# Small indirect transfers of gate and token number, in one run each or in fives between weight-form jobs

## The chip, the cores and the metric

One core of a Trainium2 chip runs the kernel. The metric is device time in microseconds (us), median of several executions. Five engines take part, each with its own instruction stream: TensorE (PE in the profile, PEld for its weight loads), VectorE (DVE), ScalarE (ACT), GpSimd (POOL) and SyncE (SP). They are tied together by semaphores written out by hand: an instruction that waits holds up everything behind it on its own engine, and nothing else.

## The reference

Attention over packed tokens, then a mixture of experts with one expert per token, then a dense layer pair. The parts that matter here:

```
x = attention(q, k, v, p)            # 4608 rows of 512
expert_idx = argmax(logits);  gate = softmax(logits)[expert_idx]
for e in 0..7:
    h = relu(x[mask] @ w1[e])        # 512 -> 1024
    out[mask] = gate * (h @ w2[e])   # 1024 -> 512
h = out @ w_in                       # 512 -> 2048
y = (h * sigmoid(h)) @ w_out         # 2048 -> 512
```

## The kernel before

**Attention** (to about 197 us of the span) writes each token's row to a slot of `x_rows` in device memory, by expert. The slots are computed on the chip, so these writes are indirect transfers from POOL, five to a batch (L1949).

**Experts** (about 200 to 846 us). 43 tiles of 128 slots, in the order of the experts. For a tile PE runs `up` (24 matmuls of 512 columns, each f32 product split into three), turns the next x, then runs `down` of the tile before and turns h. All tiles but the ends run in a loop (`pe.Fori`). `expert(t)` reads the tile's expert from a table on the chip, and `up` waits for that expert's weights chunk by chunk (`w_done`). With these inputs expert 0 has 9 tiles, experts 1 and 2 one each, expert 3 has 14, expert 4 and expert 5 have five each, and 6 and 7 share the last eight. This is read from where the conversions below are let go.

**Weight conversion.** `weights` has two slots, so expert e shares a slot with e-2. `convert(load, ...)` on ACT handles the eight chunks of an expert: wait for the chunk in `stage`, cast it (L1106), start the load of the chunk three ahead (L365, `to_stage`). `lo_chunk` on POOL (L1933) subtracts and raises `w_done`. Through `slot_free` the first half waits until the last `up` of expert load-2 has run, and the second half until its last `down`.

**Weight forms.** The dense layers use seven forms of each block of `w_in` and `w_out`: sums and differences, 16 jobs in all. A job is: ACT issues two loads of 256 KB into a buffer `fm` (`raw_in_buffer`, L1147 and L1149), POOL makes four sums in it (`sums_in` L1966 to L1971, `sums_out` L1977 to L1982), ACT writes 896 KB out (`forms_out`, L1155). There are two buffers. The jobs are needed only after the experts.

**Gate and token number.** Each token's pair (gate, number), 8 bytes, goes from `aux_all` to its slot in `aux_rows` with 40 indirect transfers of up to 128 pairs (L1960), and comes back in slot order into `aux_c` with 36 (L1992). They are needed only after the experts as well.

**The order on POOL** is the order in which its code is written: `lo_chunk` of expert 1; the 40 transfers of L1960; expert 2 and four jobs of `w_in`; expert 3 and four more; the 36 transfers of L1992; expert 4 and four jobs of `w_out`; expert 5 and four more; experts 6 and 7. ACT has the same order with `convert` and `make_forms(mat, i0)`, and issues none of the transfers of L1960 and L1992.

Of the kernel before, what the change touches and what calls it, by code (L numbers as in the profile page):

```python
# [35 lines left out]
B, H, S, D = 8, 8, 576, 64  # L36
NPK = 32
DM = H * D
E, F, F2 = 8, 1024, 2048
N = B * S  # L40
HALF = S // 2
TPB = -(-S // P)
TOK = [min(P, S - k * P) for k in range(TPB)]
# [11 lines left out]
NCH = 8  # L55
# [4 lines left out]
NPR = F2 // P // 2  # L60
NSB = N // HW
SLOT = 2 * 7 * HW * 4
NROWT = N // P
# [56 lines left out]
def attention_moe_mlp(nc, qT, kT, vM, vT, pD, emb, tau, w1, w2, w_in, w_out, cst, out):  # L120
    with ExitStack() as ctx:
# [38 lines left out]
        aux_all = a.put("aux_all", [P, B * TPB, 2], F32)  # L160
# [3 lines left out]
        slot_u = a.put("slot_u", [P, B * TPB], U32)  # L164
# [34 lines left out]
        m = bs.behind()  # L199
# [35 lines left out]
        aux_rows_d = nc.dram_tensor("aux_rows", (NROW, 2), F32, kind="Internal").ap()  # L235
# [3 lines left out]
        def sem(name):  # L239
            return ctx.enter_context(nc.semaphore(name))  # L240
# [39 lines left out]
        gstep0, gaps_done, spread_done, pstep, place_done = (  # L280
            sem("gstep0"), sem("gaps_done"), sem("spread_done"), sem("pstep"), sem("place_done"))
        root_done, gstep, gexp_in, gexp_done, gate_done = (
            sem("root_done"), sem("gstep"), sem("gexp_in"), sem("gexp_done"), sem("gate_done"))
        aux_zeroed, lane_done, aux_set, aux_out, aux_in, tok_done = (
            sem("aux_zeroed"), sem("lane_done"), sem("aux_set"), sem("aux_out"), sem("aux_in"), sem("tok_done"))
# [64 lines left out]
        def expert_chunk(e, i):  # L350

            if isinstance(e, int):
                v1, v2 = w1[e].rearrange("(c p) f -> p c f", p=P), w2[e].rearrange("(c p) n -> p c n", p=P)
            else:
                v1 = w1[bass.ds(e, 1)].rearrange("o (c p) f -> p (o c) f", p=P)
                v2 = w2[bass.ds(e, 1)].rearrange("o (c p) n -> p (o c) n", p=P)
            return v1[:, i:i + 1, :] if i < KD else v2[:, 2 * (i - KD):2 * (i - KD) + 2, :]
# [602 lines left out]
        def _(act):  # L960
# [138 lines left out]
            def hi_chunk(load, slot, i, ahead):  # L1099

                act.wait_ge(w_in_stage[i % NST], 16 * (2 * (load - 1) + i // NST + 1))
                if isinstance(slot, int):
                    w = weights[:, slot, 0, i * CH:(i + 1) * CH]
                else:
                    w = weights[:, bass.ds(slot, 1), 0, i * CH:(i + 1) * CH].rearrange("p o w -> p (o w)")
                act.copy(w, stage[:, i % NST, :]).then_inc(hi_done, 1)  # L1106
                if ahead is not None:
                    act.wait_ge(w_done, NCH * load + i)
                    to_stage(act, i + NST - 1, ahead)
# [10 lines left out]
            def convert(load, slot, after):  # L1120

                for i in range(NCH):
                    if not (isinstance(load, int) and load < 2):
                        slot_free(load, i)
                    j = i + NST - 1
                    hi_chunk(load, slot, i, expert_chunk(load, j) if j < NCH else after and after(j - NCH))


            act.wait_ge(s1_done, 2 * B)
# [8 lines left out]
            def raw_in_buffer(mat, i):  # L1138

                n, uses = i % 2, mat * NPR // 2 + i // 2  # L1140
                if uses:
                    act.wait_ge(fm_dma[n], 48 * uses)
                for h in range(2):
                    lo = (NPR * (1 - h) + i) * P
                    to = fm[n][:, 2 * h:2 * h + 2, :]
                    if mat:
                        act.dma_start(to.rearrange("p f k -> p (f k)"), w_out[lo:lo + P, :]).then_inc(fm_dma[n], 16)  # L1147
                    else:
                        act.dma_start(to.rearrange("p f (c k) -> p (f c) k", c=2),  # L1149
                                      w_in.rearrange("(c p) f -> p c f", p=P)[:, :, lo:lo + P]).then_inc(fm_dma[n], 16)  # L1150

            def forms_out(mat, i):

                act.wait_ge(fm_sum, NPR * mat + i + 1)
                act.dma_start(w_forms_d[mat, i], fm[i % 2]).then_inc(fm_dma[i % 2], 16)  # L1155

            def make_forms(mat, i0):

                raw_in_buffer(mat, i0)
                raw_in_buffer(mat, i0 + 1)  # L1160
                forms_out(mat, i0)
                raw_in_buffer(mat, i0 + 2)
                forms_out(mat, i0 + 1)
                raw_in_buffer(mat, i0 + 3)
                forms_out(mat, i0 + 2)
                forms_out(mat, i0 + 3)

            act.wait_ge(place_done, 1)
            for par in range(2):
                act.wait_ge(scat[par], 16 * TPB * (B // 2))  # L1170
            for load in range(2, E - 2):
                convert(load, load % 2, lambda i: expert_chunk(load + 1, i))
                make_forms(load // 4, load % 2 * 4)
            convert(E - 2, 0, lambda i: expert_chunk(E - 1, i))
            convert(E - 1, 1, None)

            def hi_w(idx, i):

# [746 lines left out]
        def _(pool):  # L1925
            def lo_chunk(load, slot, i):

                pool.wait_ge(hi_done, NCH * (load - 1) + i + 1)
                if isinstance(slot, int):
                    w = weights[:, slot, :, i * CH:(i + 1) * CH]  # L1930
                else:
                    w = weights[:, bass.ds(slot, 1), :, i * CH:(i + 1) * CH].rearrange("p o a w -> p (o a) w")
                pool.tensor_tensor(w[:, 1, :], stage[:, i % NST, :], w[:, 0, :].bitcast(F32), ALU.subtract).then_inc(w_done, 1)  # L1933
# [6 lines left out]
            for b in range(B):  # L1940
                for k in range(TPB):
# [6 lines left out]
                    n, m = TPB * b + k, TOK[k]  # L1948
# [3 lines left out]
                lo_chunk(1, 1, i)  # L1952


            pool.wait_ge(aux_zeroed, 16)
            pool.wait_ge(aux_set, 1)
            pool.wait_ge(gate_done, 1)
            for n in range(B * TPB):
                m = TOK[n % TPB]
                pool.indirect_dma_start(out=aux_rows_d, out_offset=bass.IndirectOffsetOnAxis(ap=slot_u[0:m, n:n + 1], axis=0),  # L1960
                                        in_=aux_all[0:m, n, :], in_offset=None).then_inc(aux_out, 16)
            def sums_in(i):

                n, to = i % 2, fm[i % 2]
                pool.wait_ge(fm_dma[n], 48 * (i // 2) + 32)
                pool.tensor_tensor(to[:, 4], to[:, 0], to[:, 1], ALU.add).then_inc(fm_step, 1)  # L1966
                pool.wait_ge(fm_step, 2 * i + 1)
                pool.tensor_tensor(to[:, 0], to[:, 2], to[:, 0], ALU.subtract)
                pool.tensor_tensor(to[:, 5], to[:, 4], to[:, 2], ALU.subtract).then_inc(fm_step, 1)
                pool.wait_ge(fm_step, 2 * i + 2)  # L1970
                pool.tensor_tensor(to[:, 6], to[:, 3], to[:, 5], ALU.subtract).then_inc(fm_sum, 1)  # L1971

            def sums_out(k):

                n, to, idx = k % 2, fm[k % 2], NPR + k
                pool.wait_ge(fm_dma[n], 48 * (idx // 2) + 32)
                pool.tensor_tensor(to[:, 4], to[:, 3], to[:, 2], ALU.subtract).then_inc(fm_step, 1)  # L1977
                pool.wait_ge(fm_step, 2 * idx + 1)
                pool.tensor_tensor(to[:, 3], to[:, 1], to[:, 3], ALU.subtract)
                pool.tensor_tensor(to[:, 5], to[:, 1], to[:, 4], ALU.subtract).then_inc(fm_step, 1)  # L1980
                pool.wait_ge(fm_step, 2 * idx + 2)
                pool.tensor_tensor(to[:, 6], to[:, 0], to[:, 5], ALU.subtract).then_inc(fm_sum, 1)  # L1982

            for load in range(2, 4):
                for i in range(NCH):
                    lo_chunk(load, load % 2, i)
                for i in range(4):
                    sums_in(4 * (load % 2) + i)
            pool.wait_ge(place_done, 1)
            pool.wait_ge(aux_out, 16 * B * TPB)  # L1990
            for n in range(NROWT):
                pool.indirect_dma_start(out=aux_c[:, n, :], out_offset=None, in_=aux_rows_d,  # L1992
                                        in_offset=bass.IndirectOffsetOnAxis(ap=slotc_u[:, n:n + 1], axis=0),
                                        ).then_inc(aux_in, 16)
            for load in range(4, 6):
                for i in range(NCH):
                    lo_chunk(load, load % 2, i)
                for k in range(4):
                    sums_out(4 * (load % 2) + k)
            for load in range(6, E):  # L2000
                for i in range(NCH):
                    lo_chunk(load, load % 2, i)


            def lo_w(idx, i):
# [112 lines left out]
```

## Time and profile before

| | |
|---|---|
| median of 3 runs | 1633.24 us (1632.58 to 1637.59) |
| the profiled execution | 1627.93 us, span 1626.1 us |
| mean granted TensorE clock | 0.953 |
| PE busy | 1469.1 us (90%) |
| POOL busy | 522.5 us (32%), ACT 501.9 us (31%), DVE 1019.9 us (63%) |
| DMA packets | 141769, 232.74 MB |

All stretches below are in us from the start of the span. In a timeline, merged instructions of one line stand as one row: start, busy time, engine, line, operation, tiles, count, and in brackets the idle time before it and what ended it. "issue" is idle time in which the engine waited for nothing that the profile shows; "remote" is a release for which no source on this core was found.

### The profile page before, as it was taken

The numbers are of one execution on the slowest core, as the hardware profiler recorded it, in microseconds if no ns is written. First come the engines' busy times: TensorE is split into PE (matmuls) and PEld (weight loads), VectorE is DVE, ScalarE is ACT, GpSimd is POOL, SyncE is SP. The second block draws the span as 40 slices with busy tenths as digits, with TensorE's granted clock in tenths as the row PEclk, the third lists the DMA queues.
The fourth block names the chain that finished last, engine by engine and source line by source line (L and its number), as shares of the span: only waits on it lengthen the run. The fifth ranks groups of instructions, "written<-read, shape, count | busy, mean of one in ns | idle before, by whom it ended". The sixth has DMA issues, their size and how long they took to land. (4 is left out here: it accounts for less than half of the span.)

```text
span 1626.1 us, 28719 instructions
## 1 busy us (share of the span) xinstructions
PE 1469.1 (90%) x10092; PEld 1326.2 (82%) x10093; DVE 1019.9 (63%) x1569; ACT 501.9 (31%) x796; POOL 522.5 (32%) x428
## 2 busy tenths in 40 slices
PE   8988882993938999999998999999998999999996
PEld 5777571882826888888878999999997999999995
DVE  4877650441404444444468888888899777777773
ACT  3666410011101001101044444444455333333330
POOL 0122466036676005416065333333325211111110
PEclk8999995997968999999999999999999999999998
DMA  7865450137707116524153444444477333333330
GB/s 281 314 258 203 146 169 1 45 110 239 250 15 241 68 44 204 189 79 148 49 194 95 131 127 125 124 126 119 124 222 225 130 130 129 129 129 129 129 129 26
DMA packets 141769, 232.74 MB, mean 143 GB/s; under 512 B 11528, under 2 KB 94856, under 8 KB 134160
## 3 DMA queue, kind: packets, MB, share of 16 engines
q1 hardware_dynamic: 104272, 146.42, 27.2%
q10 hardware_dynamic: 26304, 57.20, 10.1%
q0 software_dynamic: 11136, 28.40, 5.2%
q8 instruction: 31, 0.51, 0.1%
q14 instruction: 26, 0.21, 0.0%
HBM read 144.86 MB, written 87.12 MB: 143 GB/s over the span
## 5 line engine op out<-in xcount | busy, mean ns | idle before, releaser
L794 PE MATMUL ps<-wf,xf 128*128 128x256 f32 x3024 | 365.2, 284 | 10.2 <-DVE xf L1808 7.3
L794 PE MATMUL ps<-xf,wf 128*128 128x256 f32 x3024 | 374.1, 285 | 0.4 <-ACT cb L1236 0.3
L794 PEld LDWEIGHTS ps<-wf,xf 128*128 128x128 f32 x3024 | 364.6, 193 | 10.8 <-DVE xf L1808 7.5
L794 PEld LDWEIGHTS ps<-xf,wf 128*128 128x128 f32 x3024 | 367.9, 193 | 0.8 <-ACT cb L1236 0.8
L794 PE MATMUL ps<-weights,xT 128*128 (+1 forms) x1032 | 252.3, 398 | 46.7 <-POOL weights L1933 27.5
L794 PE MATMUL ps<-weights,hT 128*128 (+1 forms) x1032 | 256.1, 403 | 39.2 <-issue 30.7
L794 PEld LDWEIGHTS ps<-weights,hT 128*128 128x128 f32 x1032 | 195.5, 193 | 85.8 <-issue 46.1
L794 PEld LDWEIGHTS ps<-weights,xT 128*128 128x128 f32 x1032 | 192.9, 190 | 88.6 <-issue 50.0
L1106 ACT CAST weights<-stage 128x1024 fp32r<-128x1024 f32 x56 | 57.7, 1051 | 499.3 <-PE ps L794 344.6
L1933 POOL TENSOR_TENSOR weights<-stage,weights 128x1024 fp32r<-128x1024 f32 x56 | 132.2, 2395 | 229.1 <-ACT weights L1106 229.1
L2017 POOL TENSOR_TENSOR h<-h,sg 128x512 f32<-128x512 f32 x72 | 103.4, 1437 | 211.4 <-ACT sg L1250 211.2
L1661 DVE TENSOR_SCALAR h_sb<-ps 128x1024 f32<-128x1024 f32 x43 | 52.7, 1225 | 184.4 <-PE ps L794 149.8
L2035 POOL DMA_INDIRECT out<-o_sb,tok_u x36 | 39.2, 1090 | 311.2 <-DVE o_sb L1854 293.0
L1667 DVE COPY y_sb<-ps 128x512 f32<-128x512 f32 x43 | 29.8, 693 | 162.9 <-PE ps L794 134.9
L1224 ACT CAST xf<-raw 128x1536 fp32r<-128x1536 f32 x36 | 53.3, 1480 | 184.6 <-PE ps L794 183.6
L1772 DVE TENSOR_TENSOR h<-h,sg 128x512 f32<-128x512 f32 x72 | 97.9, 1360 | 0.1
L1243 ACT ACTIVATE sg<-h 128x512 f32<-128x512 f32 x72 | 45.5, 632 | 152.2 <-DVE h L1760 152.2
L1808 DVE TENSOR_TENSOR xf<-xf_f,xf 128x2048 fp32r<-128x2048 f32 x36 | 83.6, 2323 | 10.5 <-ACT xf L1229 10.5
L1949 POOL DMA_INDIRECT x_rows<-x_row,slot_u x40 | 38.4, 960 | 156.6 <-DVE slot_u L1469 147.2
L1229 ACT CAST xf<-xf_f 128x2048 fp32r<-128x2048 f32 x36 | 68.8, 1912 | 43.1 <-DVE xf_f L1793 43.1
L2009 POOL TENSOR_TENSOR wf<-wf_f,wf 128x512 fp32r<-128x512 f32 (+1 forms) x40 | 52.9, 1359 | 69.4 <-ACT wf L1180 69.4
L1674 DVE CAST hT<-ps 128x1024 fp32r<-128x1024 f32 x43 | 52.6, 1224 | 33.0 <-remote 28.6
(212 smaller groups left out, 1750.1 us busy)
## 6 DMA issues: line engine op xcount, KB each, us to landing
g_rows<-h SPq DMA_DIRECT2D x144, 256.0 KB, 2.7
raw<-g_rows SPq DMA_DIRECT2D x36, 1024.0 KB, 5.0
stage<-w ACTq DMA_DIRECT2D x53, 512.0 KB, 4.0
w_forms<-fm ACTq DMA_DIRECT2D x16, 896.0 KB, 4.3
x_in<-x_rows SPq DMA_DIRECT2D x43, 256.0 KB
y_rows<-y_sb SPq DMA_DIRECT2D x43, 256.0 KB
wf_f<-w_forms SPq DMA_DIRECT2D x12, 896.0 KB, 5.8
q_sb<-qT SPq DMA_DIRECT2D x8, 1152.0 KB
```

The source lines that it names most:

```text
L794: mm = pe.matmul(o, left(a_), right(b_), start=first and n == 0, stop=last and n == 2)
L1106: act.copy(w, stage[:, i % NST, :]).then_inc(hi_done, 1)
L1224: act.copy(gf[c][:, 0, 0:3, :], raw[c][:, 1:4, :]).then_inc(g_hi, 1)
L1229: act.copy(gf[c][:, 0, 3:7, :], gf_f[c][:, 1, 3:7, :]).then_inc(g_hi, 1)
L1243: act.activation(sg23, h23[i % 2], ACT.Sigmoid).then_inc(sig23_done, 1)
L1661: dve.tensor_scalar(h_sb, ps[:, 0:2, :].rearrange("p n k -> p (n k)"), 0.0, None, ALU.max).then_inc(relu_done, 1)
L1674: dve.tensor_copy(hi, src).then_inc(hT_hi, 1)
L1772: dve.tensor_tensor(h23[i % 2], h23[i % 2], sg23, ALU.mult).then_inc(g23_done, 1)
L1808: dve.tensor_tensor(gf[c][:, 1, 3:7], gf_f[c][:, 1, 3:7], gf[c][:, 0, 3:7].bitcast(F32), ALU.subtract).then_inc(g_lo, 1)
L1933: pool.tensor_tensor(w[:, 1, :], stage[:, i % NST, :], w[:, 0, :].bitcast(F32), ALU.subtract).then_inc(w_done, 1)
L2009: lo = pool.tensor_tensor(wf[i][:, 1, f0:f1], wf_f[i][:, 1, f0:f1], wf[i][:, 0, f0:f1].bitcast(F32), ALU.subtract)
L2017: pool.tensor_tensor(h, h, sg01, ALU.mult).then_inc(g01_done, 1)
```

## The change

The work is the same, in another order on POOL and ACT. After expert 1's conversion, POOL alternates five transfers of L1960 with one job of `w_in`, eight times; ACT serves all eight jobs at once. Then experts 2, 3 and 4 are converted with nothing between them. Then POOL alternates four or five transfers of L1992 with one job of `w_out`, eight times, and experts 5, 6 and 7 follow. The order of the jobs' loads and writes on ACT keeps its pattern, over eight jobs instead of four. SP, PE and DVE are not edited.

```diff
-            for load in range(2, E - 2):
-                convert(load, load % 2, lambda i: expert_chunk(load + 1, i))
-                make_forms(load // 4, load % 2 * 4)
-            convert(E - 2, 0, lambda i: expert_chunk(E - 1, i))
-            convert(E - 1, 1, None)
+            make_forms(0)
+            for load in range(2, E):
+                convert(load, load % 2, lambda i: expert_chunk(load + 1, i) if load + 1 < E else None)
+                if load == 4:
+                    make_forms(1)
...
-            for n in range(B * TPB):
-                m = TOK[n % TPB]
-                pool.indirect_dma_start(out=aux_rows_d, ...).then_inc(aux_out, 16)
...
-            for load in range(2, 4):
-                for i in range(NCH):
-                    lo_chunk(load, load % 2, i)
-                for i in range(4):
-                    sums_in(4 * (load % 2) + i)
-            pool.wait_ge(place_done, 1)
-            pool.wait_ge(aux_out, 16 * B * TPB)
-            for n in range(NROWT):
-                pool.indirect_dma_start(out=aux_c[:, n, :], ...).then_inc(aux_in, 16)
-            for load in range(4, 6):
-                for i in range(NCH):
-                    lo_chunk(load, load % 2, i)
-                for k in range(4):
-                    sums_out(4 * (load % 2) + k)
...
+            for i in range(NPR):
+                for n in range(i * TPB, (i + 1) * TPB):
+                    aux_to_slots(n)
+                sums_in(i)
+            for load in range(2, 5):
+                load_lo(load)
+            pool.wait_ge(place_done, 1)
+            pool.wait_ge(aux_out, 16 * B * TPB)
+            for k in range(NPR):
+                for n in range(k * NROWT // NPR, (k + 1) * NROWT // NPR):
+                    aux_in_order(n)
+                sums_out(k)
+            for load in range(5, E):
+                load_lo(load)
```

`NPR` is 8, `TPB` 5, `NROWT` 36. `aux_to_slots(n)` issues the transfer of L1960, `aux_in_order(n)` that of L1992, and `load_lo(load)` the eight `lo_chunk` of an expert.

## Rows read from the trace of the kernel before

**Rows 1.** Waits of TensorE: line waited for, us in total, times, longest.
```profile
PE ps L794 <- issue: 48.7, 25, 9.0
```

**Rows 2.** Timeline of TensorE: `up` of two neighbouring tiles at the normal pace.
```profile
761.95 5.73 PE L794 MATMUL ps<-weights,xT 128*128 x24
...
774.25 5.73 PE L794 MATMUL ps<-weights,xT 128*128 x24
```

**Rows 3.** Timeline of TensorE: `up` of two neighbouring tiles, first slow stretch between.
```profile
236.12 5.71 PE L794 MATMUL ps<-weights,xT 128*128 x24
...
287.86 5.73 PE L794 MATMUL ps<-weights,xT 128*128 x24
```

**Rows 4.** Timeline of TensorE: the same around the second slow stretch.
```profile
452.40 3.24 PE L794 MATMUL ps<-weights,xT 128*128 x13
...
503.14 5.72 PE L794 MATMUL ps<-weights,xT 128*128 x24
```

**Rows 5.** Timeline of TensorE: `up` of tiles 10, 11 and 12.
```profile
361.62 5.73 PE L794 MATMUL ps<-weights,xT 128*128 x24
...
399.90 4.36 PE L794 MATMUL ps<-weights,xT 128*128 x12 [25.75 <-POOL weights L1933]
...
414.97 5.70 PE L794 MATMUL ps<-weights,xT 128*128 x24
```

**Rows 6.** The small transfers: ns least/median/most, first and last start in us.
```profile
L1960 POOL DMA_INDIRECT aux_rows<-aux_all,slot_u x40: 899/962/992, 227.8 to 276.8; - x40
L1992 POOL DMA_INDIRECT aux_c<-aux_rows,slotc_u x36: 943/947/987, 441.8 to 485.7; - x36
```

**Rows 7.** Timeline of all engines inside the first slow stretch: one load, one matmul.
```profile
265.07 0.28 PEld L794 LDWEIGHTS ps<-weights,hT 128*128 128x128 f32 x1 [2.50 <-issue]
...
266.47 0.59 PE L794 MATMUL ps<-weights,hT 128*128 x1 [2.21 <-issue]
```

**Rows 8.** Timeline of VectorE: the releases at the end of both slow stretches.
```profile
284.08 1.22 DVE L1661 TENSOR_SCALAR h_sb<-ps 128x1024 f32<-128x1024 f32 x1 [31.22 <-remote]
...
492.47 1.23 DVE L1674 CAST hT<-ps 128x1024 fp32r<-128x1024 f32 x1 [15.34 <-remote]
```

**Rows 9.** Windows: length, busy of PE, PEld, DVE, ACT, POOL, PEclk, DMA share, GB/s.
```profile
228.00:240.00 12.00, 12.00 (x60) 10.01 (x59) 3.21 (x4) 0.00 (x0) 9.26 (x10) 1.00 0.45 46
...
255.00:265.00 10.00, 3.15 (x6) 1.28 (x5) 0.00 (x0) 0.00 (x0) 7.56 (x9) 0.50 0.02 1
```

**Rows 10.** Timeline of GpSimd: first and last of two shorter runs of indirect transfers.
```profile
181.88 0.96 POOL L1949 DMA_INDIRECT x_rows<-x_row,slot_u  x1 [10.22 <-DVE slot_u L1469]
...
196.13 0.90 POOL L1949 DMA_INDIRECT x_rows<-x_row,slot_u  x1 [0.31 <-issue]
...
759.85 0.96 POOL L2026 DMA_INDIRECT yg_first<-y_rows,place_u  x1
...
766.15 0.94 POOL L2026 DMA_INDIRECT yg<-y_rows,place_u  x1 [0.30 <-issue]
```

**Rows 11.** Timeline of GpSimd: expert 2, two of the jobs, experts 3 and 5.
```profile
343.93 9.48 POOL L1933 TENSOR_TENSOR weights<-stage,weights 128x1024 fp32r<-128x1024 f32 x4 [66.26 <-ACT weights L1106]
362.16 9.50 POOL L1933 TENSOR_TENSOR weights<-stage,weights 128x1024 fp32r<-128x1024 f32 x4 [8.74 <-ACT weights L1106]
375.94 0.73 POOL L1966 TENSOR_TENSOR fm<-fm 128x256 f32<-128x256 f32 x1 [4.28 <-DMA fm<-w_in]
...
378.91 0.72 POOL L1966 TENSOR_TENSOR fm<-fm 128x256 f32<-128x256 f32 x1
...
397.27 18.79 POOL L1933 TENSOR_TENSOR weights<-stage,weights 128x1024 fp32r<-128x1024 f32 x8 [2.13 <-ACT weights L1106]
...
609.03 9.48 POOL L1933 TENSOR_TENSOR weights<-stage,weights 128x1024 fp32r<-128x1024 f32 x4 [78.69 <-ACT weights L1106]
```

**Rows 12.** The page, DMA issues: KB each, median us from issue to landing.
```profile
w_forms<-fm ACTq DMA_DIRECT2D x16, 896.0 KB, 4.3
...
fm<-w_in ACTq DMA_DIRECT2D x16, 256.0 KB, 4.2
```

More of the change, by code:

```diff
@@ L1125, in convert @@
                     j = i + NST - 1
-                    hi_chunk(load, slot, i, expert_chunk(load, j) if j < NCH else after and after(j - NCH))
+                    hi_chunk(load, slot, i, expert_chunk(load, j) if j < NCH else after(j - NCH))
             act.wait_ge(s1_done, 2 * B)
@@ L1155, in forms_out, with make_forms @@
                 act.dma_start(w_forms_d[mat, i], fm[i % 2]).then_inc(fm_dma[i % 2], 16)
[L1157 to L1166, printed above, removed]
+            def make_forms(mat):
+                for i in range(NPR):
+                    raw_in_buffer(mat, i)
+                    if i:
+                        forms_out(mat, i - 1)
+                forms_out(mat, NPR - 1)
             act.wait_ge(place_done, 1)
@@ L1952, in _ @@
                 lo_chunk(1, 1, i)
-            pool.wait_ge(aux_zeroed, 16)
-            pool.wait_ge(aux_set, 1)
-            pool.wait_ge(gate_done, 1)
-            for n in range(B * TPB):
-                m = TOK[n % TPB]
-                pool.indirect_dma_start(out=aux_rows_d, out_offset=bass.IndirectOffsetOnAxis(ap=slot_u[0:m, n:n + 1], axis=0),
-                                        in_=aux_all[0:m, n, :], in_offset=None).then_inc(aux_out, 16)
             def sums_in(i):
@@ L1982, in sums_out, with aux_to_slots, aux_in_order @@
                 pool.tensor_tensor(to[:, 6], to[:, 0], to[:, 5], ALU.subtract).then_inc(fm_sum, 1)
-            for load in range(2, 4):
-                for i in range(NCH):
-                    lo_chunk(load, load % 2, i)
-                for i in range(4):
-                    sums_in(4 * (load % 2) + i)
-            pool.wait_ge(place_done, 1)
-            pool.wait_ge(aux_out, 16 * B * TPB)
-            for n in range(NROWT):
+            def aux_to_slots(n):
+                m = TOK[n % TPB]
+                pool.indirect_dma_start(out=aux_rows_d, out_offset=bass.IndirectOffsetOnAxis(ap=slot_u[0:m, n:n + 1], axis=0),
+                                        in_=aux_all[0:m, n, :], in_offset=None).then_inc(aux_out, 16)
+            def aux_in_order(n):
                 pool.indirect_dma_start(out=aux_c[:, n, :], out_offset=None, in_=aux_rows_d,
@@ L1994, in _, with load_lo @@
                                         ).then_inc(aux_in, 16)
-            for load in range(4, 6):
+            def load_lo(load):
                 for i in range(NCH):
                     lo_chunk(load, load % 2, i)
-                for k in range(4):
-                    sums_out(4 * (load % 2) + k)
-            for load in range(6, E):
-                for i in range(NCH):
-                    lo_chunk(load, load % 2, i)
+            pool.wait_ge(aux_zeroed, 16)
+            pool.wait_ge(aux_set, 1)
+            pool.wait_ge(gate_done, 1)
+            for i in range(NPR):
+                for n in range(i * TPB, (i + 1) * TPB):
[11 more added lines that the diff above has]
+                load_lo(load)
             def lo_w(idx, i):
```

## The prediction, made before the changed kernel was run

> **What bounds the kernel now.** I read the shares of busy time first: TensorE is busy 90% of the span, so only its idle time and its slow time can be won. Next the waits of TensorE. The largest entry names no releaser at all: 48.7 us of "issue" [rows 1]. The timeline of TensorE shows where it lies. Two neighbouring tiles of an expert normally start 12.30 us apart [rows 2]. Twice they don't: one tile starts at 236.12 and the next at 287.86 [rows 3], and another pair at 452.40 and 503.14 [rows 4]. These two tiles took 51.74 and 50.74 us, so 39.4 and 38.4 us are lost. The third loss stands in the same timeline: `up` of tile 11 starts at 399.90 after an idle time that the low half of the weights ended [rows 5]. From tile 10 to tile 12 it is 53.35 us instead of 24.60, so 28.8 us are lost.
>
> What runs in the two slow stretches? The timeline of GpSimd answers: the 40 small transfers start from 227.8 to 276.8 and the 36 from 441.8 to 485.7 [rows 6], and little else is different. The slow tiles lie inside or just behind them. The matmul of a pair follows its weight load 1.40 us later, though each takes only 0.28 and 0.59 us [rows 7]. VectorE, which has no part in the transfers, is let go only at 284.08 and 492.47, by a releaser that isn't on the list [rows 8]. The DMA engines are not full: their share is 0.45 in the first 12 us, with TensorE at full pace, and 0.02 in the slow part, with the granted clock at 0.50, which is the 1.2 GHz level [rows 9]. So bandwidth isn't the limit. Something that all engines need in order to issue is taken by a long run of small transfers, and the clock falls after TensorE has been starved, not before: 12.00 of 12.00 us busy at 1.00 stands ahead of it.
>
> How long must a run be? In the first stretch TensorE is at full pace until 240, which is 12 us or nine or ten transfers after 227.8 [rows 9]. Shorter runs do nothing: six transfers at 759.85 to 766.15 [rows 10] leave the tile beside them at 12.30 us [rows 2], and ten at 181.88 to 196.13, with two pauses of under 2 us, have nothing behind them. A tidy estimate fits both long runs. From the first start to the release of VectorE it is 56.3 us for 40 and 50.7 us for 36: 1.41 us for each, both times. That is also the step of 1.40 us in [rows 7]. They are issued every 1.26 us (49.0/39) [rows 6]. If each holds the common resource for 1.41 us, the backlog grows by 0.15 us with each, and it is over 1 us after eight. This is my inference; no row shows the resource.
>
> **The change, part by part.**
>
> *Fives instead of 40 and 36.* POOL issues five in 6.3 us. Then comes one form job: its first sum and that of the next job start at 375.94 and 378.91 [rows 11], so a job is 3.0 us. By the estimate the five leave 0.75 us of backlog, which the 3.0 us clear four times over. The spacing, one transfer in 1.86 us (9.3/5), is wider than the 1.52 us of the ten transfers of L1949 ((196.13+0.90-181.88)/10) that did no harm. I take both stretches as won: -39.4 and -38.4. The bounds are 0 (nothing is won) and these values; a loss instead is rival E.
>
> *Do the jobs keep up?* A buffer's cycle is write out 4.3, load 4.2, sums 3.0, some 11.5 us [rows 12], and there are two buffers, so a job each 5.8 us. POOL needs 9.3 us a round in the first block and 4.5 x 1.25 + 3.1 = 8.7 us in the second. POOL sets the pace, ACT and the DMAs are covered.
>
> *The first block.* Eight rounds of 9.3 us from 227.8 end at 302.3. What queues behind on POOL and on ACT is expert 2's conversion. Before, its first low half started at 343.93, when tile 8 had gone through `up`. Without the first stall that moment is 39.4 us earlier, at 304.5. The block ends 2 us before that, and 1 us before the cast that goes ahead of it. If it ran 9 us longer it would still cost nothing: the four chunks take 9.5 us [rows 11], they would be done at 314.0, and tile 10 asks for them at 322.2 (361.62-39.4). Beyond that each us of POOL is a us of TensorE. ACT's last write of forms is issued right behind the last sum.
>
> *The second loss, the middle.* Before, four jobs stood between experts 2 and 3: POOL finished expert 2 at 371.66 and began expert 3 at 397.27 [rows 11]. Now expert 3 follows at once. In the old times its chunks would be done every 2.36 us from 374.1, the fourth at 381.2; `up` of tile 11 could start at 373.9 by its own pace and would end 1.65 us behind the fourth chunk, at 382.8 instead of 379.6. So 3.2 of the 28.8 us stay, and 25.6 are won. What is late next is the conversion itself.
>
> *The second block.* Expert 4 follows expert 3, and the 36 transfers and eight jobs start at about 370 and take 8 x 8.7 = 70 us, to 440. Expert 3 has 14 tiles, and expert 5's conversion can't begin before they are through `up`: 609.03 less 103 is 506 [rows 11]. The cover is 66 us. SP's loads of the forms and the gathers wait for what is now done earlier.
>
> *Form jobs beside tiles.* Four jobs ran while TensorE stood still; now they run beside tiles. From 414.97 to 452.40, three tiles beside four jobs took 37.43 instead of 36.90 us [rows 4, 5]: +0.5. The other bound is 0.
>
> Sum: -39.4 - 38.4 - 25.6 + 0.5 = -102.9. Against the profiled execution, 1627.9 - 102.9 = 1525.0. That execution lies 5.3 us under the median of 1633.24, so the median is 1530.
>
> *A rule that points elsewhere.* What the stall looks like is starved instruction issue. The Trainium skill (Runtime: NRT & Kernel Launch, Instruction fetch mechanics) says that a taken branch whose target is outside the fetched pages makes the engine wait for a fetch, and that fetch is otherwise hidden. By that rule the loop's first pass would be the cause of the first stretch. The first stretch does lie at the start of the loop, but the second lies far inside it, in a pass like all others; the result by that rule is rival C.
>
> **The rivals.**
>
> A (forecast), 0.58: both stalls go, 1530. For it: the short runs, and 1.41 us found twice.
>
> B, 0.18: the stalls shrink by half. The small transfers (8 bytes a piece) may weigh more than the rows of 2 KB in the harmless runs, and now 896 KB writes lie beside all of them. Half of 77.8 stays: 1569, or anything from 1545 to 1600.
>
> C, 0.04: the first stall belongs to the start of the loop, not to the transfers, and stays: 1530 + 39.4 = 1570. Against it: TensorE had been through the branch at 236.12 and was at full pace to 240.
>
> D, 0.10: each transfer costs the same about 1 us of TensorE's time wherever it stands, as 77.8/76 gives. Only the middle is won: 1530 + 77.8 = 1608. The change then does not do what its order suggests. Against it: the six at 759.85 cost nothing. The Trainium skill (DMA: Bandwidth & Descriptors, Rules for kernel authors) says of many small transfers to coalesce them, since they are mostly overhead; by that rule a spacing without coalescing wins nothing.
>
> E, 0.08, slower: the state needs long to end. VectorE is released 6.3 us after the last small transfer of the first run and 5.8 us after that of the second (284.08-277.8, 492.47-486.7). The pause between fives is only 3.0 us. If the state, once entered, outlasts the pause, it spans the whole block. In the slow part TensorE got some 7 us of work done in 47 us, 0.16. First block: 74.5 + 6.3 us long, 9.5 free, 0.84 x 71.3 = 60 lost instead of 39.4. Second: 70 + 5.8, 0.84 x 66.3 = 56 instead of 38.4. With the middle won: +20.6 + 17.6 - 25.6 = +12.6, so 1646. It decides from the point where the pause is shorter than the time the state takes to end.
>
> The remaining 0.02 are cases in which such gains and losses cancel.
>
> **How the numbers follow.** A measurement of this kernel can tell about 0.3% (5 us) from no change. The likeliest is A, with its own range 1522 to 1545: below, if the middle's 3.2 us and the 5.3 us between profile and median vanish; above, if each block keeps a few us. The range of 1520 to 1600 holds A, B and C, together 0.80. It leaves out D and E. Faster: A, B, C and D, 0.90. Same 0.02. Slower: E, 0.08.
>
> **What would show it.** Right: no entry of tens of us named "issue"; every tile of experts 0 and 3 about 12.3 us apart, beside fives that are 6.3 us long with 3.0 us of sums between; granted clock 1.00 there; tile 11 starting at about 335 and waiting in steps of the chunks for some 3 us; POOL idle from 440 to about 505. Wrong: matmuls 1.4 us behind their loads inside the blocks (B or E), only in the first (C), or a loss of about 1 us for every transfer (D). Wrong in the middle: a wait on L1933 ahead of tile 10 or 11 that is longer than 4 us, which would mean that the first block was later than 311.

## The result and the profile after

The kernel before took 1633.27 us (1632.58 to 1637.59) and the changed one 1537.83 us (1536.16 to 1547.05), medians of four runs each: ratio 0.9422, interval 0.9381 to 0.9463. In a second comparison, with six and eleven executions, the changed kernel took 1544.07 against 1632.15 us, ratio 0.9464 (0.9435 to 0.9493). The forecast was 1530, range 1520 to 1600.

The profiled execution took 1537.02 us. From the changed kernel's page, its span and the busy time of each engine:

```profile
span 1535.2 us, 28719 instructions
...
PE 1456.4 (95%) x10092; PEld 1322.2 (86%) x10093; DVE 1020.4 (66%) x1569; ACT 502.3 (33%) x796; POOL 521.9 (34%) x428
```

The span fell from 1626.1 to 1535.2 us, by 90.9 where the sum said 102.9. Mean granted clock 0.983, before 0.953. Four of TensorE's waits, the three largest first (line, us in total, times, longest):

```profile
PE ps L630 <- DVE logit L1420: 10.3, 12, 2.4
PE ps L794 <- POOL weights L1930: 7.7, 8, 3.5
PE ps L794 <- DVE xf L1805: 7.2, 1, 7.2
...
PE ps L788 <- DMA x_in<-x_rows: 2.6, 1, 2.6
```

The 48.7 us of "issue" [rows 1] are gone from this list. The lines with L630 and L1805 are attention and the start of the dense layers. A window in the first block and one over the second (length, busy of PE, PEld, DVE, ACT, POOL, granted clock, DMA share, GB/s):

```profile
230.00:265.00 35.00, 34.57 (x170) 28.62 (x169) 13.82 (x15) 0.00 (x0) 27.81 (x32) 1.00 0.73 136
...
385.00:455.00 70.00, 70.00 (x343) 58.31 (x342) 32.23 (x35) 0.00 (x0) 57.90 (x69) 1.00 0.58 203
```

In the second block TensorE is busy 70.00 of 70.00 us at clock 1.00. Before, the clock was 0.50 from 255 to 265, beside the 40 transfers [rows 9], and 0.50 again from 465 to 475, beside the 36, with TensorE busy 1.84 of 10.00 us. The timeline of TensorE, `up` of tiles 3, 4, 8, 9, 10, 11 and 12, and a wait between:

```profile
238.26 5.73 PE L794 MATMUL ps<-weights,xT 128*128 x24
...
250.56 5.73 PE L794 MATMUL ps<-weights,xT 128*128 x24
...
300.41 5.73 PE L794 MATMUL ps<-weights,xT 128*128 x24
...
308.75 0.66 PE L788 MATMUL ps<-ident,x_in 128*128 128x128 f32 x4 [2.61 <-DMA x_in<-x_rows]
...
318.56 5.71 PE L794 MATMUL ps<-weights,xT 128*128 x24
...
331.23 1.65 PE L794 MATMUL ps<-weights,xT 128*128 x6 [0.17 <-POOL weights L1930]
...
350.12 1.65 PE L794 MATMUL ps<-weights,xT 128*128 x6 [3.54 <-POOL weights L1930]
...
365.26 5.70 PE L794 MATMUL ps<-weights,xT 128*128 x24
```

Tile 3, which lay in the first slow stretch [rows 3], now takes 12.30 us (238.26 to 250.56). Tiles 8 and 10 don't: 18.15 and 18.89 us. That is the part of the gain that is missing. The sum by stretches of this timeline:

| stretch | before | after | difference | forecast |
|---|---|---|---|---|
| to tile 3 | 236.12 | 238.26 | +2.1 | 0 |
| tile 3 | 51.74 | 12.30 | -39.4 | -39.4 |
| tiles 4 to 11 | 127.11 | 114.70 | -12.4 | -25.1 |
| tiles 12 to 15 | 88.17 | 49.14 | -39.0 | -38.4 |
| from tile 16 | | | -2.2 | 0 |
| span | 1626.1 | 1535.2 | -90.9 | -102.9 |

In the forecast's column tiles 4 to 11 hold the 25.6 of the middle and the +0.5.

Why are they late? The timeline of GpSimd: the first transfer of the second five, two waits for a load of `w_in`, then experts 2, 3 and 4 in one row, and the last sum of the second block:

```profile
239.18 0.99 POOL L1977 DMA_INDIRECT aux_rows<-aux_all,slot_u  x1 [0.16 <-issue]
...
284.72 0.73 POOL L1956 TENSOR_TENSOR fm<-fm 128x256 f32<-128x256 f32 x1 [8.77 <-DMA fm<-w_in]
...
314.13 0.74 POOL L1956 TENSOR_TENSOR fm<-fm 128x256 f32<-128x256 f32 x1 [7.98 <-DMA fm<-w_in]
...
328.60 56.64 POOL L1930 TENSOR_TENSOR weights<-stage,weights 128x1024 fp32r<-128x1024 f32 x24 [2.15 <-ACT weights L1106]
...
453.23 0.74 POOL L1972 TENSOR_TENSOR fm<-fm 128x256 f32<-128x256 f32 x1
```

POOL waits in this block for loads: 8.77 and 7.98 us here, 3.08 and 3.00 us at two other jobs, 22.8 us together. So expert 2's first low half starts at 328.60, and tile 10, ready at about 331, gets its chunks one by one. The first chunk of expert 3 is the ninth in that row, done at about 350, and tile 11 can't start before it (350.12). The loads are late because the writes ahead of them are. ACT issues a load only when the write that empties the buffer has landed, so the time between the two issues is that of the write (timeline of ACT's queue):

```profile
239.05 0.34 ACTq L1155 DMA_DIRECT2D w_forms<-fm  x1
...
247.10 0.94 ACTq L1149 DMA_DIRECT2D fm<-w_in  x2
...
273.40 0.52 ACTq L1155 DMA_DIRECT2D w_forms<-fm  x1
...
289.95 0.94 ACTq L1149 DMA_DIRECT2D fm<-w_in  x2
```

8.05 and 16.55 us. The six that can be read so are 8.0, 10.0, 13.0, 16.5, 14.8 and 9.6 us, where [rows 12] had a median of 4.3. In the second block the first is 4.2 us (393.3 to 397.5), and POOL finishes its last sum at 454.0.

### The profile page after: what moved, and what is told of

Read it like the earlier page. It is cut to its first block and busy times, and to the rows that moved or that the text cites. A ratio compares the mean times of both kernels' runs of the same rounds, so it can differ in the third digit from the quotient of the medians.

```text
span 1535.2 us, 28719 instructions
## 1 busy us (share of the span) xinstructions
PE 1456.4 (95%) x10092; PEld 1322.2 (86%) x10093; DVE 1020.4 (66%) x1569; ACT 502.3 (33%) x796; POOL 521.9 (34%) x428
## 5 line engine op out<-in xcount | busy, mean ns | idle before, releaser
L794 PE MATMUL ps<-weights,xT 128*128 (+1 forms) x1032 | 249.0, 396 | 9.7 <-POOL weights L1930 7.7
L794 PE MATMUL ps<-weights,hT 128*128 (+1 forms) x1032 | 249.9, 398 | 3.5 <-DVE hT L1673 3.5
L1946 POOL DMA_INDIRECT x_rows<-x_row,slot_u x40 | 38.4, 960 | 158.7 <-DVE slot_u L1466 149.3
L1805 DVE TENSOR_TENSOR xf<-xf_f,xf 128x2048 fp32r<-128x2048 f32 x36 | 83.1, 2307 | 10.5 <-ACT xf L1226 10.5
L1785 DVE TENSOR_TENSOR xf_f<-raw 128x512 f32<-128x512 f32 x36 | 25.4, 707 | 63.4 <-PE ps L794 63.4
```

What stands on the lines that cost most here:

```text
L794: mm = pe.matmul(o, left(a_), right(b_), start=first and n == 0, stop=last and n == 2)
L1805: dve.tensor_tensor(gf[c][:, 1, 3:7], gf_f[c][:, 1, 3:7], gf[c][:, 0, 3:7].bitcast(F32), ALU.subtract).then_inc(g_lo, 1)
```

## The experiments

Two questions. Does the spacing of the small transfers alone end the stalls, and what does it need: a kind of transfer, a number, a pause, a rate? And why did the writes in the first block take twice to four times as long?

### The pauses alone

The order of before. After every fifth small transfer stand four sums on scratch that depend on one another.

```diff
+            def pause(ops):
+                for _ in range(ops):
+                    if paused:
+                        pool.wait_ge(pause_step, len(paused))
+                    paused.append(1)
+                    pool.tensor_tensor(junk[:, 0:HW], zero[:, 0:HW], zero[:, HW:2 * HW], ALU.subtract).then_inc(pause_step, 1)
...
+                if n % 5 == 4:
+                    pause(4)
```

> The order of the kernel before, every job where it was. Only addition: on GpSimd, after each five of the 40 and of the 36 small transfers, four sums on a scratch tile (about 3 us) that nobody needs. Theory (a long unbroken run of indirect transfers starves the issue of all engines, and a pause of 3 us lets it recover): both slow tiles fall from 51.7 and 50.7 to 12.3-13 us, the middle loss of 28.8 us stays, so about 1633-78 = 1555 us. Rival (it is the place or the company of the form jobs that helps, not the pause): both slow tiles stay at about 51 us, 1633. Rival (the first stretch belongs to the start of the loop): the first stays, the second goes, 1594. Rival (about 1 us for each transfer, wherever it stands): the losses are spread over more tiles, 1633.

Measured: 1548.43 us, ratio 0.9505 (0.9453 to 0.9557), span 1541.7. One pause on GpSimd, two rows of TensorE's timeline (`up` of tile 3 and the `down` behind it), TensorE's window over the first block, and its largest wait:

```profile
231.03 3.18 POOL L1964 TENSOR_TENSOR junk<-zero 128x256 f32<-128x256 f32 x4
...
232.62 5.71 PE L795 MATMUL ps<-weights,xT 128*128 x24
238.53 5.72 PE L795 MATMUL ps<-weights,hT 128*128 x24
...
230.00:290.00 60.00, 60.00 (x296) 50.12 (x295) 27.43 (x29) 0.00 (x0) 49.84 (x59) 1.00 0.24 42
...
PE ps L795 <- POOL weights L1934: 25.3, 1, 25.3
```

TensorE is busy 60.00 of 60.00 us in this window, at clock 1.00. The 40 transfers run from 225.0 to 296.4, and every tile beside them takes 12.25 or 12.26 us; the tiles beside the 36 (398.1 to 464.3) take 12.29 or 12.30. On the two stretches, from tile 3 to tile 4 and from tile 12 to tile 16, that is 39.5 and 38.9 us less than before. A pause of 3.2 us after five is enough by itself; the form jobs have no part in it but the time they take. The third loss stays, as [rows 5] had it (25.3 us of waiting).

### The order alone

The changed order, but each group of transfers in one run ahead of its eight jobs.

```diff
-            for i in range(NPR):
-                for n in range(i * TPB, (i + 1) * TPB):
-                    aux_to_slots(n)
-                sums_in(i)
+            for n in range(B * TPB):
+                aux_to_slots(n)
+            for i in range(NPR):
+                sums_in(i)
```

> The changed order, but the 40 transfers in one run and then the eight jobs of w_in, and the 36 in one run and then the eight jobs of w_out. Theory: both stalls are back (a tile of about 50 us in each stretch), only the middle is won, about 1605-1612 us. Rival (the order of the jobs does it): no slow tile, about 1538. A second question: in the changed kernel the write of the forms took 8 to 16 us beside the small writes, instead of 3.5 to 5 us before. If the small writes cause that, the writes here, behind the run, take 3.5 to 5.5 us again; if the place beside expert 0's tiles causes it, they take 8 us or more.

Measured: 1606.68 us in one execution, span 1604.8. TensorE's wait, `up` of tiles 3 and 4, and one write and the load behind it:

```profile
PE ps L794 <- issue: 49.1, 23, 9.7
...
238.82 5.71 PE L794 MATMUL ps<-weights,xT 128*128 x24
...
292.27 5.98 PE L794 MATMUL ps<-weights,xT 128*128 x24
...
283.35 0.34 ACTq L1155 DMA_DIRECT2D w_forms<-fm  x1
286.88 0.94 ACTq L1149 DMA_DIRECT2D fm<-w_in  x2
```

Both stalls stand as before: tile 3 takes 53.45 us, tile 14 takes 48.43. The third loss is gone (tile 10 takes 12.63 and tile 11 takes 15.13 us). So the two parts of the change add up, each with its own loss. With the tile behind each, the two runs cost 41.6 and 37.6 us here, where before it was 39.4 and 38.4. And the first write behind the run of 40 takes 3.5 us, the next five take 6.2, 5.1, 4.7, 4.5 and 5.7 us. That is short of the 8 to 16.5 us: eight jobs in a row beside expert 0's tiles are not what makes the writes so slow.

### Tens instead of fives

Ten transfers and two jobs in turn in the first block (shown), nine and two in the second.

```diff
-            for i in range(NPR):
-                for n in range(i * TPB, (i + 1) * TPB):
+            for i in range(0, NPR, 2):
+                for n in range(i * TPB, (i + 2) * TPB):
                     aux_to_slots(n)
                 sums_in(i)
+                sums_in(i + 1)
```

> The changed kernel with ten transfers and two jobs in turn, four times in each block, instead of five and one, eight times (nine and two in the second block). The share of pauses is the same, only the run is twice as long, 12.6 us. Backlog inference (0.15 us more with each transfer, trouble from about 1 us): at ten the trouble just begins, 0 to 3 us lost in each run, 0 to 20 us in all. Rival (a state that begins 9 to 10 us into a run and takes about 6 us to end, whatever the backlog): each run loses 3 + 6 us, 60 to 70 us in all, 1600. Rival (only the share counts): as the changed kernel, 1538.

Measured: 1539.25 us in one execution. `up` of tiles 3 and 4:

```profile
233.25 5.73 PE L794 MATMUL ps<-weights,xT 128*128 x24
...
250.23 5.72 PE L794 MATMUL ps<-weights,xT 128*128 x24
```

16.98 us instead of 12.30, and further tiles of 13.7, 13.9, 16.6 and 14.2 us, some 14 us in the first block; in the second 12.7, 13.3, 14.0 and 13.5, some 4.3 us. Ten in a row already do some harm. The total still comes out like the changed kernel's, for two reasons. The first block ends sooner (expert 2's low half starts at 316.69), and tiles 9 and 10 take 12.26 and 12.60 us. And tile 3 started 5.0 us sooner in this execution than in that of the changed kernel, which is no merit of the order. The write at 240.28 takes 8.7 us here too (the load behind it is issued at 249.03), the next 12.7, and the four after them 5.4 to 13.5.

### The jobs together, away from the small writes

The first block keeps the fives, with a pause in place of the job. All 16 jobs stand behind expert 4: eight alternate with the 36 reads, eight follow.

```diff
-            make_forms(0)
...
                 if load == 4:
+                    make_forms(0)
                     make_forms(1)
...
-                sums_in(i)
+                pause(4)
...
-                sums_out(k)
+                sums_in(k)
+            for k in range(NPR):
+                sums_out(k)
```

> The changed kernel without form jobs beside the 40 small writes: the fives of the first block alternate with four sums on a scratch tile, and all 16 jobs follow expert 4 (eight of them alternate with the 36 transfers, eight follow). Theory (the small writes slow the 896 KB writes beside them, so that the first block ended 22 us late and the conversions of experts 2 and 3 with it): the first block ends at about 304 us, tiles 9 to 12 lose 3 to 4 us instead of 15, all jobs end before expert 5 asks at about 500 us, so 10 to 13 us faster than the changed kernel, 1525 to 1528. Rival (the late tiles have another cause, such as tile loads behind the traffic of the jobs in general): no gain, 1538, or the loss moves behind expert 4. Rival (without a real job the pause does not help): 1575.

Measured: 1523.31 us, ratio 0.9338 (0.93 to 0.9375). A write of forms and the load behind it, between small reads; `up` of tiles 9 and 10; TensorE's window over most of the second block:

```profile
378.73 0.34 ACTq L1156 DMA_DIRECT2D w_forms<-fm  x1
382.79 0.93 ACTq L1150 DMA_DIRECT2D fm<-w_in  x2
...
310.78 5.71 PE L795 MATMUL ps<-weights,xT 128*128 x24
...
323.04 5.71 PE L795 MATMUL ps<-weights,xT 128*128 x24
...
370.00:440.00 70.00, 70.00 (x344) 58.41 (x343) 32.69 (x35) 0.00 (x0) 58.24 (x69) 1.00 0.60 204
```

The same jobs of `w_in`, with five or four indirect transfers between, write in 3.6 to 4.1 us when these transfers read `aux_rows`, and in 8 to 16.5 us when they write it. All tiles from 3 to 9 take 12.25 us. From tile 3 to tile 12 it is 113.50 us (237.26 to 350.76); before it was 178.85, the changed kernel has 127.00, and the forecast of -39.4, -25.6 and +0.5 gives 114.4. The jobs end at 488, ahead of expert 5's conversion (505.49).

### Which kind of transfer

From here on the kernels are the changed one, with extra transfers on POOL ahead of experts 5, 6 and 7, into device memory that nobody reads. Here: 20 plain ones of 128 x 8 bytes, 20 indirect ones of the same size, 20 indirect ones with rows of 2 KB.

```diff
+            run("plain", 20)
+            load_lo(5)
...
+            run("small", 20)
+            load_lo(6)
...
+            run("rows", 20)
+            load_lo(7)
```

> The changed kernel with three unbroken runs of 20 extra transfers from GpSimd, all into tensors that nobody reads, in stretches where GpSimd is idle and the tiles are 12.29 us apart: behind the second block 20 plain transfers of 128 x 8 bytes to fixed rows; behind expert 5's conversion 20 indirect writes of 8 bytes a row; behind expert 6's 20 indirect writes of 2 KB a row. Theory by the small pieces (8 bytes a piece do it): the plain and the small indirect runs each cost about 20-25 us of tile time, the 2 KB run nothing. Theory by the run (any indirect transfers in a long run): small indirect and 2 KB both cost 15-25 us, plain ones nothing or the same. Theory by the beginning of the loop: none costs anything.

Measured, in one execution (1557.20 us): the transfers (ns least/median/most, first and last start), a window over each of the three runs, and the last matmul that is held up behind the rows of 2 KB:

```profile
L2028 POOL DMA_DIRECT2D probe_s<-zero x20: 537/540/599, 442.9 to 453.1; - x20
L2030 POOL DMA_INDIRECT probe_s<-zero,slot_u x20: 903/962/1030, 536.1 to 560.1; - x20
L2032 POOL DMA_INDIRECT probe_l<-zero,slot_u x20: 899/961/980, 612.6 to 636.5; - x20
...
443.00:454.00 11.00, 11.00 (x56) 9.21 (x55) 4.97 (x7) 0.00 (x0) 10.60 (x20) 1.00 0.39 119
...
536.00:561.00 25.00, 16.29 (x74) 12.46 (x72) 4.37 (x4) 0.00 (x0) 19.10 (x20) 0.85 0.08 23
...
612.00:638.00 26.00, 16.31 (x74) 12.51 (x73) 4.37 (x4) 0.00 (x0) 19.46 (x21) 0.82 0.55 201
...
640.83 0.45 PE L826 MATMUL ps<-ident,h_sb 128*128 128x128 f32 x1 [0.36 <-issue]
```

The plain ones, issued twice as densely (one in 0.54 us), cost TensorE nothing. The indirect ones cost it 15.1 us (two tiles of 26.16 and 13.47) and with 256 times the bytes 17.0 us. So the size of a row is not what does it, and 20 plain transfers do nothing. The plain run was over in 10.8 us, though, and no longer one was made. Both indirect runs lie deep inside the loop of tiles, so its start is no condition either.

The losses in this kernel and the next three are read from the distances of tiles, not from the totals of single executions: tile 3 starts anywhere from 229.1 to 242.0 in the executions of this document. Nothing of a loss comes back later. From tile 12 to the last tile it is 400.65 us here and 369.19 in the changed kernel, 31.5 us more, where the two runs cost 32.1.

### How long a run

Unbroken indirect runs of 10, 15 and 30.

```diff
+            run("small", 10)
...
+            run("small", 15)
...
+            run("small", 30)
```

> The changed kernel with extra unbroken runs of 10, 15 and 30 indirect writes of 8 bytes a row, in the same three quiet stretches. Backlog inference (trouble from about the eighth, then nearly no progress until the run is over and worked off): losses of about 0-4, 8-10 and 27-30 us, so a line with a step of about 1.3 us for each transfer beyond some 8. Rival (about 1 us for each transfer): 10, 15 and 30 us. Rival (the state takes 6 us to end once it has begun): 8-10, 15 and 34 us.

Measured, in one execution (1578.33 us): tiles of 16.20 us for the ten; 22.77 and 13.31 for the fifteen; 29.64 and 23.59 for the thirty. Less the normal pace this is a series with the runs above (36 and 40 are those of the kernel before; the 36 read, the others write):

| transfers in one run | 10 | 15 | 20 | 30 | 36 | 40 |
|---|---|---|---|---|---|---|
| TensorE loses, us | 3.9 | 11.5 | 15.1 | 28.7 | 38.4 | 39.4 |

The loss does not begin with the first transfer. From ten to forty each further one adds about 1.2 us on the mean (35.5 / 30), most of the 1.26 us that its issue takes. Each length was timed once, and the steps between are uneven.

When does the harm end? VectorE's last instruction that is released late, behind the ten, the fifteen and the thirty, which start at 451.25, 548.67 and 621.54:

```profile
465.52 0.69 DVE L1667 COPY y_sb<-ps 128x512 f32<-128x512 f32 x1 [8.68 <-remote]
...
569.81 1.23 DVE L1661 TENSOR_SCALAR h_sb<-ps 128x1024 f32<-128x1024 f32 x1 [16.27 <-remote]
...
664.03 0.69 DVE L1667 COPY y_sb<-ps 128x512 f32<-128x512 f32 x1 [13.56 <-remote]
```

That is 14.3, 21.1 and 42.5 us from the first transfer, or 1.43, 1.41 and 1.42 us for each. Behind the 20 of 8 bytes it is 28.6 us (536.08 to 564.69), and behind the 20 of 2 KB 28.3 (612.58 to 640.83), 1.43 and 1.41 for each, and for the 40 and the 36 it was 1.41 [rows 8]. So the figure of the prediction holds from ten to forty and for both sizes of a row. The lag behind the last transfer is no constant: 2.0, 2.7, 5.2, 5.8 and 6.3 us after 10, 15, 30, 36 and 40. It grows by about 0.15 us with each transfer, as the backlog of the prediction does.

### How long a pause

25 in fives with one sum between (a five each 6.92 us), 25 in fives with two (7.73 us), 20 in tens with two (13.96 us).

```diff
+            run("small", 25, 5, 1)
...
+            run("small", 25, 5, 2)
...
+            run("small", 20, 10, 2)
```

> The changed kernel with 25, 25 and 20 extra indirect writes of 8 bytes a row in the three quiet stretches: fives with one sum of about 0.75 us between them, fives with two sums (1.5 us), tens with two sums. Backlog inference (0.15 us more with each transfer, so a five leaves 0.75 us and a ten 1.5 us, which a pause of that length clears): the first and second cost nothing or under 2 us, the third under 5 us. Rival (the pause must be about the 3 us of a form job): the first two cost 15-25 us as an unbroken run would.

The arguments of `run` are the kind, the number, how many stand in a group, and how many sums follow a group.

Measured, in one execution (1559.38 us): `up` of tiles 20 and 21, beside the first of the three, and VectorE's last late release:

```profile
456.99 5.71 PE L797 MATMUL ps<-weights,xT 128*128 x24
...
484.94 8.51 PE L797 MATMUL ps<-weights,xT 128*128 x24 [1.20 <-DVE xT L1654]
...
483.18 0.69 DVE L1652 CAST xT<-ps 128x512 fp32r<-128x512 f32 x1 [2.99 <-remote]
```

27.95 us, and 15.05 for the next: 18.5 lost. The second run costs nothing, the third 14.0 us. My expectation for the first was wrong, and against my own figure: five at 1.41 us need 7.05 us, and a five had 6.92. With 7.73 us they had room. Between one transfer in 1.38 us and one in 1.55 the whole loss appears. The backlog can't say how large the loss is, 18.5 us for 25, but it says when it ends: the last late release is 35.6 us behind the first transfer (447.54 to 483.18), 1.43 us for each of the 25, as in a run without pauses. So a small backlog was enough, and the harm went on until all of it was worked off.

### Rate or burst

24 in twos with one sum between, 20 in tens with four sums, and 25 with rows of 2 KB in fives with two sums.

```diff
+            run("small", 24, 2, 1)
...
+            run("small", 20, 10, 4)
...
+            run("rows", 25, 5, 2)
```

> The changed kernel with extra indirect writes in the three quiet stretches: 24 of 8 bytes a row in twos with one sum of 0.75 us between them (about 1.6 us for each transfer); 20 of 8 bytes in tens with four sums, 3 us, between them (1.56 us each on the mean, but ten in a row); 25 of 2 KB a row in fives with two sums (1.54 us each). Theory (a server that takes 1.41 us for each, so that only the backlog counts): 0; about 4 us for each ten, as the lone ten lost, 6 to 8 in all; 0. Rival (a pause must be at least 1.5 us long to help, as fives with 0.75 us lost 18.5 and fives with 1.5 us lost nothing): the first loses 15-20 us. Rival (only the mean rate counts): all three nothing.

Measured, in one execution (1550.33 us): the twos and the rows of 2 KB cost nothing. The tens have 15.6 us each, more than the 14.1 they need, and still cost 8.6 us (tiles of 16.08, 15.46 and 13.93). A pause of one sum, 0.75 us, is enough where only two stand between; 3 us are too few behind ten. VectorE's last late release comes 14.5 and 14.3 us behind the first transfer of each ten. So the pause need not be long, and the mean rate isn't all. What fits is the backlog of the moment, which a run of ten takes past some 1 us by the prediction's estimate. Where exactly the harm begins isn't shown.

### The two best, side by side

The changed kernel once more, and the one with the jobs together, six executions of each on one chip.

> The changed kernel itself, beside the next one on the same chip: 0.942 of before, 1530-1540 us.

> The kernel with fives and sums on a scratch tile first and all 16 form jobs behind expert 4, again, beside the changed kernel. Theory (the first block's form writes are slow beside the small writes and hold up the conversions): 10-14 us faster than the changed kernel. Rival (the difference of the first comparison was between chips): within 5 us of it.

Measured: 1544.07 us (1538.27 to 1549.63), ratio 0.9464 (0.9435 to 0.9493), and 1529.16 us (1525.67 to 1531.51), ratio 0.9368 (0.9341 to 0.9396). The jobs together are 14.9 us faster, and the two groups of runs don't overlap. TensorE's waits for weights in the second:

```profile
PE ps L795 <- POOL weights L1931: 2.9, 4, 0.9
```

In the changed kernel they are 7.7 us (above). Its slow writes came again in the second profile: 8.5, 11.4, 12.6, 14.4, 11.4 and 5.9 us, and tile 10 took 18.97 us. The wait for `x_in` at tile 8 did not (12.29 us there); tile 9 took 13.62 instead. From tile 3 to tile 12 it was 122.10 us, against 127.00 in the first profile, because the first block was shorter: 91.6 us (233.7 to 325.3) instead of 96.5.

## Why the prediction was right, and where it was short

**Both stalls: right in size, and in mechanism as far as it was named.** -39.4 forecast and measured, -38.4 forecast and -39.0 measured. The pauses alone won both (39.5 and 38.9), the order alone neither. The clock followed TensorE's work, as said: 1.00 wherever TensorE was kept busy.

**1.41 us for each transfer.** This was an inference from two releases of VectorE [rows 8] and a step inside the stall [rows 7]. It has held as a duration: 1.41 to 1.43 us for each transfer from the first start to the last late release, in runs of 10, 15, 20, 30, 36 and 40. It has held as a condition: no loss at one transfer in 1.55 us, 18.5 us lost at one in 1.38. So has the idea of a backlog: twos and fives free, tens not, in spite of enough time on the average. What the common resource is, no row shows.

**Small or indirect.** The text above spoke of small transfers and gave rival B a reason from their size. Size has no part: 15.1 and 17.0 us for 8 bytes and 2 KB. So the runs of `x_rows` in [rows 10] must have been harmless for their number and pauses, not for their rows of 2 KB.

**The middle: the term that was mis-sized.** The forecast won 25.6 of 28.8 us, less 0.5 for jobs beside tiles; 12.4 were won. The step that failed is "POOL sets the pace, ACT and the DMAs are covered". It took a write at 4.3 us from [rows 12], where nearly every write had run with no small writes beside it. With 8 to 16.5 us the buffer's cycle is 15 to 24 us (8 to 16.5 + 4.2 + 3.0), so up to 12 us a job from two buffers, where a round of POOL is 9.3. The first block ended at 326.5 instead of 304.4 (302.3, and 2.1 for the later start), 22 us late, and 22.8 us of waits for loads account for it. The slack worked out was 9 us, and "beyond that each us of POOL is a us of TensorE": 22 less 9 is 13, and 12.7 us are missing. The second profile says the same: its block is 17.2 us longer than the 74.4 forecast, less 9 is 8.2, and 7.7 us are missing (122.10 less 114.4). So the rule for the slack was right, and only the block's length wrong. The 12.7 us fall, from the timeline, on tile 10 (6.6 us more than normal), tile 8 (5.9, its `x_in` late) and tiles 4 and 9 (1.1), less 0.4 on tile 11 and the 0.5 for jobs beside tiles, which did not come. The late `x_in` needs no place of its own in the sum: tile 11 could not start before expert 3's first chunk was done at about 350, and without that wait tiles 10 and 11 would have waited so much longer. Tile 11 was to start at about 335 and started at 350.12. The prediction had named the sign, a wait ahead of tile 10, but the waits for weights are in steps, the longest 3.5 us: its threshold of 4 us for one wait would have missed it.

**Tile 11.** 3.2 us were to stay. It took 15.13 to 15.14 us in both profiles of the changed kernel and 15.07 to 15.18 in all others with this order, so 2.8 to 2.9 us stayed. Right.

**The second block.** POOL was done at 454.0 instead of 440. It began at 385.4, not 370, since the first had passed its lateness on, and took 68.6 us of the 70 forecast. Expert 5 wasn't touched: POOL stood idle for 65.7 us ahead of its conversion at 519.63. The slow-down beside tiles (+0.5) was not seen here: 12.29 us each.

**The rivals.** B: no share of the stalls stayed; tiles 3 and 12 to 15 are at the normal pace. C: the first stall went with the transfers' spacing, and runs in the middle of the loop brought new ones, while every pass takes the loop's branch and the others keep their 12.25 to 12.30 us. The rule on branches and fetches (the Trainium skill, Runtime: NRT & Kernel Launch, Instruction fetch mechanics) is not borne out as the cause here: a branch alone stalls nothing. The trace of the kernel before also has just one packet on an instruction queue from 225 to 290, where TensorE has 14 waits named "issue". D: 25 transfers in fives with two sums cost nothing, so the cost is not a constant per transfer. By the rule on coalescing (the Trainium skill, DMA: Bandwidth & Descriptors, Rules for kernel authors) spacing alone would have won nothing, and it won 78.3 us in "The pauses alone". Whether fewer and larger transfers would have done as well, no run here shows. E: the state doesn't take a fixed 6 us to end. Its lag behind the last transfer was 2.0 us after ten and 6.3 after forty, and the fives with two sums never brought it on.

**What was luck.** The median lay 0.8 us above the profiled execution, not 5.3 us. That hid 4.5 of the 12 us that the sum was too low. In the second comparison the median lay 5.8 us above the profiled execution (1544.07 and 1538.27), and the forecast was 14 us too low.

**What stays open.** Which resource the indirect transfers hold. It isn't the input from VectorE that TensorE waits for: in the first stretch before, VectorE was done with `hT` at 252.9, and from 256 to 283 the matmuls that read it still came one by one. How large a backlog starts the harm. Whether plain transfers in a run longer than 10.8 us stay harmless. Why a write of 896 KB is slow beside small indirect writes and not beside small indirect reads: the two differ in direction and in the tensor they touch, and no run separated these.

## What to carry to other kernels

A large "issue" wait of TensorE, with VectorE held by an unnamed releaser and the clock falling behind it, asks for a look at GpSimd's list. Here ten or more indirect transfers in a row, at 1.26 us each, held up TensorE and VectorE, and with a break of two short operations (1.5 us) after every five nothing was lost. Put the work that fills the breaks where its own transfers have been timed beside what it alternates with; here the scratch sums filled them better than the jobs did. And when a cover is worked out as "the slower of two paces", take each pace from a stretch in which the new neighbour runs too, or let the range carry a doubling of it. In this case a write took up to four times as long.

## What the runs showed of the hardware

- In unbroken runs of 10, 15, 20, 30, 36 and 40 indirect transfers from GpSimd, the last late release of TensorE or VectorE comes 1.41 to 1.43 us times their number behind the first transfer, with rows of 8 bytes and (for 20) of 2 KB, while GpSimd issues one in 1.26 us. TensorE lost 3.9, 11.5, 15.1, 28.7, 38.4 and 39.4 us beside them, and 17.0 beside 20 with rows of 2 KB. 20 plain transfers of the same bytes, one in 0.54 us, cost 0.
- Twos with a break of 0.75 us and fives with 1.5 us cost 0; fives with 0.75 us cost 18.5 for 25; tens with 1.5 us cost 14.0 for 20, and with 3 us 8.6.
- A write of 896 KB took 3.5 to 6.2 us with no small transfers beside it (DMA share 0.77, 272 GB/s in "The order alone", 285 to 325), 3.6 to 4.2 beside small indirect reads (0.60, 204 GB/s), and 5.4 to 16.5 beside small indirect writes (0.73, 136 GB/s in the changed kernel). Beside the small writes the DMA engines were nearly as busy and moved half as many bytes.
